# Gated attention and two projections on one core: carries by pairs of runs, run ends copied by ScalarE, and another order at a tile's end

## The chip, the cores and the metric

The program runs on one core of a Trainium2 chip. Five engines work at once, each through its own list of instructions, and wait for one another by semaphores: TensorE (PE in the profile; its weight loads are PEld), VectorE (DVE), ScalarE (ACT), GpSimd (POOL), and SyncE (SP), which here issues all DMAs. The metric is the time on the device of one execution, in microseconds (us), taken as the median of several runs.

## The reference, cut to what matters

The first layer is a recurrence over 768 tokens for each of 4 x 8 heads of 48 channels. A complex state decays by a complex factor `a`, whose magnitude is first held to at most 0.999:

```python
mag = np.sqrt(a_re * a_re + a_im * a_im)
scale = np.minimum(mag, 0.999) / (mag + 1e-06)
a_re_n, a_im_n = (a_re * scale, a_im * scale)
for t in range(S):
    new_re = ar * S_re - ai * S_im          # ar, ai: a_re_n, a_im_n of token t
    new_im = ar * S_im + ai * S_re
    kv = np.einsum('bhd,bhe->bhde', k[:, :, t], v[:, :, t])
    S_re, S_im = (new_re + kv, new_im)
    y[:, :, t] = np.einsum('bhd,bhde->bhe', q[:, :, t], S_re)
```

Then `g = softplus(x @ w_in)`, `x2 = g @ w_out` (384 to 2048 to 384 channels), and last `((x2 @ w1) * (x2 @ w2)) @ w3 @ w_out2`. There are 3072 tokens, and everything is float32.

## The kernel before, in words

**Tiles.** The 3072 tokens are 8 tiles (`NT`) of 384 (`T`), two to a batch entry. Channels lie on the 128 partitions in 3 groups (`G`), so a tile of a channel quantity is 128x1152 (`GT`). The recurrence is written as attention: `p` is the running product of `a` from the start of the batch entry, q is multiplied by `p` and k by its inverse, and a tile's scores, mask, outputs and state are matmuls in 6 steps (`NG`: 3 chunks of 128 tokens by 2 halves of the heads).

**Preparing a tile** (the functions with `prep_` in their names) is VectorE's main work. ScalarE squares both parts of `a` (`prep_squares`), VectorE adds them (`prep_m2_`), and ScalarE makes an inverse root by a logarithm (`prep_log`), an exponential and a square (`prep_root`, `prep_root_square`; `prep_rsqrt` is both). VectorE sharpens the root (`prep_newton`), makes the scale (`prep_scale_start`, `prep_scale`) and applies it to the two parts of `a` (`prep_a`). The product is taken in two levels. The 384 tokens of a channel are 48 runs (`NR`) of 8 tokens (`RUN`). `prep_run` multiplies along all runs at once, 7 steps. `prep_carry_start` copies the runs' ends into `gp`, behind a 1 or the product handed on from the tile before, and `prep_carry` makes a running product over the 48 ends by doubling, with distances 1, 2, 4, 8, 16 and 32. Each of these steps is one complex product (`cmul`): two multiplications that write 2n elements, a drain, a subtraction and an addition of n elements, a drain. `prep_by` and `prep_p_` apply the carries; then come q, the inverse of p's squared magnitude (`prep_p2_`, `prep_inv_newton`) and the keys (`prep_keys`, `prep_keys_end`).

**High and low parts.** A float32 matmul is made of three matmuls with operands split in a high part (a copy by ScalarE in another format) and a low part (a subtraction by VectorE): `x1_high`/`x1_low` for the layer's input, `g_high`/`g_low` for the softplus.

**Slots.** The main loop is one slot n for each tile, with 8 rounds j (`NP1`), written out by hand for every engine. In round j of slot n:

- TensorE does `up(n, j+1)` (2 x 128 of the 2048 hidden channels, 18 matmuls), `scores(n+1, j)`, `down(n, j)` (18 matmuls) and `outputs(n+1, j)`, the attention steps for the next tile and only while j < 6. In round 6 it does `up(n+1, 0)` after `down(n, 6)`; `down(n, 7)` waits until round 0 of the next slot, behind `up(n+1, 1)`. `up(n+1, 0)` and the scores share the two banks `ps_ay`; the other `up` use `ps_p`.
- ScalarE does `softplus(n, j+1)` (absolute value, exponential, logarithm) and `g_high(n, j+1)`, with `y_out` (an attention output to SBUF), the key transposes (`k_by_tokens`) and pieces of preparation in between.
- VectorE does `mask_scores(n+1, j)`, `add_relu(n, j+1)`, which ends the softplus and frees its PSUM banks, and `g_low(n, j+1)`. Around them lie the pieces of preparation of tile n+2, from the tables `before_mask`, `after_mask` and `after_sum`, and at the end of the slot the first pieces of tile n+3 (`if nxt_prep`, slots 0 to 4).

The waits that matter here: `up(n, j+1)` waits for `add_relu(n, j)` (semaphore `p_sum`, the same banks); `scores(n+1, 0)` waits for `add_relu(n, 0)`, which frees `ps_ay`; `down(n, j)` waits for `g_low(n, j)`; `up(n+1, 0)` waits for `x1_low(n+1)`, which waits for `x1_high`, for the DMAs of the attention outputs, and so for the last `y_out`.

Before slot 0, tiles 0 and 1 are prepared on VectorE with nothing of a slot beside them, and the attention of tile 0 is done with the pieces of tile 1 between its steps (the list `between`). After slot 7 comes a stage of 289 us with little of VectorE in it.

## Time and profile before

| | us |
|---|---|
| median of 3 runs | 974.49 (972.68 to 975.05) |
| the profiled execution, its own time | 974.95 |
| its span, first to last instruction | 973.2 |
| TensorE busy | 914.6 (94%) |
| VectorE busy | 599.0 (62%) |
| ScalarE busy | 435.9 (45%) |
| slot 0 (from the first `up` to that of slot 1) | 84.32 |
| slots 1 to 5 | 71.33, 70.57, 70.97, 70.25, 71.00 |
| slots 6 and 7 | about 64 each |

A slot is read off TensorE: it begins where the first matmul into `ps_ay` by line 1347 starts, which is `up(n, 0)`. VectorE's 62% is a mean over stages that differ: in slots 1 to 5 it is busy for about 64 of 71 us, in the last stage for a fifth.

### The profile page before, as it was taken

Reading aid. Unit: us, or ns where it says so; the run is one execution under the profiler, and the core shown is the slowest. Engines: PE = TensorE matmul, PEld = TensorE weight load, DVE = VectorE, ACT = ScalarE, POOL = GpSimd, SP = SyncE. Lnnn points to the kernel's source line nnn. Section 1 sums busy time; section 2 is a strip of 40 time slices with the busy share of each in tenths; the row PEclk is TensorE's granted clock in tenths of the full one; section 3 lists DMA queues with packets and bytes.
Section 4 is the critical chain, followed back from the end, with each engine's and each line's share of the span. In section 5 each row is a group of like instructions: output and inputs, shape, how many; then the busy total and the mean of one; then the engine's idle time right before and its main releaser. Section 6 shows DMA issues by size and latency. Waiting matters only on the chain.

```text
span 973.2 us, 14349 instructions
## 1 busy us (share of the span) xinstructions
PE 914.6 (94%) x5352; PEld 806.3 (83%) x5352; DVE 599.0 (62%) x976; ACT 435.9 (45%) x619; POOL 70.5 (7%) x58
## 2 busy tenths in 40 slices
PE   4997749999999999999999999999999999999998
PEld 1555649989989899999899999999788888888887
DVE  4978888999898999899989733356121212121211
ACT  5264353674664664764864654587102020202011
POOL 0000000000000000000000000000222222222221
PEclk9999669999999999999999999999999999999999
DMA  9587291390570570570660540421101010101000
GB/s 335 186 245 220 66 217 59 126 218 24 149 205 14 158 196 13 158 198 14 186 168 13 166 95 9 168 79 40 35 1 65 1 65 0 65 0 65 0 33 33
DMA packets 97878, 99.50 MB, mean 102 GB/s; under 512 B 6928, under 2 KB 88848, under 8 KB 97808
## 3 DMA queue, kind: packets, MB, share of 16 engines
q1 hardware_dynamic: 97808, 98.59, 35.2%
q8 instruction: 41, 0.67, 0.3%
q14 instruction: 29, 0.24, 0.1%
HBM read 63.96 MB, written 29.88 MB: 96 GB/s over the span
## 4 chain that ended last, share of the span: by engine, by line
PE 71%; DVE 16%; ACT 4%; DVEq 3%; DMA 3%; issue 2%; SPq 1%; ACTq 0%
PE ps_p L1347 8%; PE ps L1347 8%; PE ps L1349 8%; PE ps L1348 8%; PE ps_p L1349 7%; PE ps_p L1348 7%; PE ps_ay L1409 4%; PE ps_p L1375 2%; DVE sp L1225 2%; PE ps_ay L1349 2%; PE ps_ay L1347 2%; PE ps_ay L1348 2%; DMA w3s<-in_w3t 2%; PE ps_k L1349 2%; PE ps_k L1347 2%
## 5 line engine op out<-in xcount | busy, mean ns | idle before, releaser
L1347 PE MATMUL ps<-g_h,wo_h 128*128 128x384 f32 x384 | 133.3, 347 | 2.3 <-DVE g_l L1232 2.3
L667 POOL TENSOR_TENSOR abl<-ab,abh 128x512 fp32r<-128x512 f32 x48 | 69.1, 1440 | 895.6 <-DVE abh L1330 895.6
L1349 PE MATMUL ps<-g_h,wo_l 128*128 128x384 f32 x384 | 129.4, 337 | 0.0
L1348 PE MATMUL ps<-g_l,wo_h 128*128 128x384 f32 x384 | 129.3, 337 | 0.0
L1347 PE MATMUL ps_p<-x1h,win_h 128*128 128x384 f32 x336 | 116.8, 348 | 5.8 <-DVE sp L1225 5.8
L1349 PE MATMUL ps_p<-x1h,win_l 128*128 128x384 f32 x336 | 112.7, 335 | 0.0
L1348 PE MATMUL ps_p<-x1l,win_h 128*128 128x384 f32 x336 | 112.5, 335 | 0.0
L1321 DVE TENSOR_TENSOR ab<-ps_ay,bc 128x512 f32<-128x512 f32 x24 | 16.6, 692 | 114.1 <-ACT bc L956 114.1
L776 ACT ACTIVATE sp<-ps_p 128x768 f32<-128x768 f32 (+1 forms) x63 | 46.1, 732 | 86.2 <-PE ps_p L1349 86.2
L789 ACT ACTIVATE g_h<-sp 128x768 fp32r<-128x768 f32 (+1 forms) x71 | 55.4, 780 | 64.4 <-DVE sp L1225 64.0
L1321 DVE TENSOR_TENSOR ab<-ps_p,bc 128x512 f32<-128x512 f32 x24 | 16.6, 692 | 103.2 <-ACT bc L956 103.2
L1225 DVE SCALAR_TENSOR_TENSOR sp<-ps_p,sp 128x768 f32<-128x768 f32 (+1 forms) x63 | 54.7, 868 | 34.8 <-ACT sp L782 31.8
L1347 PEld LDWEIGHTS ps<-g_h,wo_h 128*128 128x128 f32 x384 | 72.8, 189 | 4.0 <-DVE g_l L1232 3.9
L1232 DVE TENSOR_TENSOR g_l<-sp,g_h 128x768 fp32r<-128x768 f32 (+1 forms) x71 | 62.3, 878 | 18.9 <-ACT g_h L789 12.6
L1348 PEld LDWEIGHTS ps<-g_l,wo_h 128*128 128x128 f32 x384 | 72.8, 190 | 0.0
L1349 PEld LDWEIGHTS ps<-g_h,wo_l 128*128 128x128 f32 x384 | 72.6, 189 | 0.0
L1409 PE MATMUL ps_ay<-stq,stk 96*128 96x128 f32 x384 | 54.1, 286 | 19.3 <-DMA vt<-in_v 13.3
L1347 PEld LDWEIGHTS ps_p<-x1h,win_h 128*128 128x128 f32 x336 | 63.2, 188 | 9.4 <-DVE sp L1225 8.9
L956 ACT ACTIVATE bc<-ps_k 128x512 f32<-128x512 f32 x24 | 14.4, 598 | 123.6 <-PE ps_k L1349 123.6
L1409 PEld LDWEIGHTS ps_ay<-stq,stk 96*128 96x128 f32 x384 | 51.4, 200 | 21.1 <-issue 19.7
L956 ACT ACTIVATE bc<-ps_p 128x512 f32<-128x512 f32 x24 | 14.4, 598 | 118.2 <-PE ps_p L1349 118.2
L1348 PEld LDWEIGHTS ps_p<-x1l,win_h 128*128 128x128 f32 x336 | 63.2, 188 | 0.0
(167 smaller groups left out, 2028.7 us busy)
## 6 DMA issues: line engine op xcount, KB each, us to landing
qk_scr<-tt SPq DMA_DIRECT2D x16, 576.0 KB, 4.8
stq<-qk_scr SPq DMA_DIRECT2D x48, 192.0 KB, 4.8
qk_scr<-pp SPq DMA_DIRECT2D x16, 576.0 KB, 3.6
stk<-qk_scr SPq DMA_DIRECT2D x48, 192.0 KB, 4.5
an<-in_a_re SPq DMA_DIRECT2D x8, 576.0 KB, 4.0
an<-in_a_im SPq DMA_DIRECT2D x8, 576.0 KB, 5.2
qk<-in_q SPq DMA_DIRECT2D x8, 576.0 KB, 7.5
qk<-in_k SPq DMA_DIRECT2D x8, 576.0 KB, 9.0
```

Of the source, the lines that this page charges most:

```text
L667: tensor_tensor(abl[:, m % AR, :], ab[:, m % 2, :], abh[:, m % AR, :].bitcast(F32), ALU.subtract).then_inc(ab_lo, 1)
L776: act(buf, ps_u[j][:, us, 0:T], ACT.Abs)
L789: act(g_h[:, j % GR, us, :], sp[:, j % 2, us, :], ACT.Copy).then_inc(g_hi, us.stop - us.start)
L956: act(bc[:, m % 2, :], ps_ab[m % 2][1], ACT.Copy).then_inc(b_ev, 1)
L1225: ve.scalar_tensor_tensor(out=buf, in0=ps_u[j][:, us, 0:T], scalar=0.0, in1=buf, op0=ALU.max, op1=ALU.add)\
L1232: ve.tensor_tensor(g_l[:, j % GR, us, :], sp[:, j % 2, us, :], g_h[:, j % GR, us, :].bitcast(F32), ALU.subtract).then_inc(g_lo, us.stop - ...
L1321: ve.tensor_tensor(ab[:, m % 2, :], ps_ab[m % 2][0], bc[:, m % 2, :], ALU.mult).then_inc(ab_mul, 1)
L1347: mm(o, wh, xh, start=start, stop=False)
L1348: mm(o, wh, xl, start=False, stop=False)
L1349: return mm(o, wl, xh, start=False, stop=stop)
L1375: last = mm(ps_w34[mi], w3s[:, c, P * mi:P * (mi + 1)], wo2s[:, c, :], start=c == 0, stop=c == NM2 - 1)
L1409: last = mm(ps_a[:, h4, :], stk[0:D2, h, cs], stq[0:D2, h, cs], start=True, stop=True)
```

## The change

1. The running product over the 48 run ends goes by pairs. `prep_carry_in` multiplies each second end by the one ahead of it (24 pairs for each group), `prep_carry` doubles over the 24 pair products (distances 1, 2, 4, 8, 16), and `prep_carry_out` multiplies the pair products into the first elements of the next pairs. That is 7 complex products in place of 6, each over fewer elements, which lie 8 bytes apart.
2. For tiles 2 to 7 the three copies of run ends are done by ScalarE (`prep_ends`) in round 2, ahead of `softplus(n, 3)`. They wait for the last run step (`runs_made`), and VectorE waits for them (`ends_out`).
3. In rounds 0 to 3 pieces move: `prep_a(., 1)` behind the mask, one carry step from ahead of `add_relu` to behind it.
4. At the end of slots 0 to 4, ScalarE does `g_high(n, 6)` and the last `y_out` ahead of the squares of `a`, `softplus(n, 7)` ahead of the logarithm, and `g_high(n, 7)` ahead of the exponential and the square of the root. VectorE adds the squares (`m2`) after `x1_low`, does `newton`, `scale start` and `scale` in one piece behind `g_low(n, 7)`, and the first `prep_a` behind `g_low(n+1, 0)`.

```diff
+            def prep_ends(m):
+                carries = gp[:, :, :].rearrange("p c (g r) -> p c g r", g=G)
+                ends = an[:, :, :].rearrange("p c (g k i r) -> p c g k i r", g=G, i=RUN, r=CR)
+                most = (NCH - 1) * CR
+                eng.wait_ge(runs_made, m + 1 - IN_SLOTS)
+                for c in range(2):
+                    act(carries[:, c, :, 1:1 + most].rearrange("p g (k r) -> p g k r", r=CR),
+                        ends[:, c, :, 0:NCH - 1, RUN - 1, :], ACT.Copy)
+                act(carries[:, :, :, 1 + most:NR], ends[:, :, :, NCH - 1, RUN - 1, 0:CR - 1], ACT.Copy).then_inc(ends_out, 1)
...
+                    if has_prep and j == 2:
+                        prep_ends(n + 2)
...
-                        if nxt_prep and j == 5:
-                            prep_squares(n + 3)
                         g_high(n, j + 1, split)
                     elif j == NP1 - 2:
                         if nxt_prep:
-                            prep_log(n + 3)
-                            prep_root(n + 3)
+                            prep_squares(n + 3)
                         if nxt:
                             for part in range(2):
                                 y_loaded(n + 1, part)
                                 x1_high(n + 1, part)
+                        softplus(n, j + 1, split)
                         if nxt_prep:
-                            prep_root_square(n + 3)
-                        softplus(n, j + 1, split)
+                            prep_log(n + 3)
                         g_high(n, j + 1, split)
+                        if nxt_prep:
+                            prep_rsqrt(n + 3)
...
+            def prep_carry_in():
+                t = gp[:, :, :].rearrange("p c (a l) -> p c a l", l=2)
+                n = GC * CR // 2
...
             def prep_carry(s_):
-                w = NR - s_
+                w = NPAIR - s_
...
+            def prep_carry_out():
+                v = gp[:, :, :].rearrange("p c (g m l) -> p c g m l", g=G, l=2)[:, :, :, 1:, 0]
+                w = NPAIR - 1
...
-            before_mask = {0: steps("a", 1), 1: steps("run", 3, 4), 2: steps("run", 7) + ["ends"] + steps("carry", 1),
-                           3: steps("carry", 8, 16, 32), 4: by[3:] + ["p"], 5: []}
+            before_mask = {0: [], 1: steps("run", 3, 4), 2: steps("run", 7) + ["ends", "carry in"],
+                           3: steps("carry", 8, 16) + ["carry out"], 4: by[3:] + ["p"], 5: []}
...
                     if nxt_prep and j == 6:
-                        prep(n + 3, not even, ["newton"])
+                        prep(n + 3, not even, ["m2"])
                     if j < NP1 - 1:
                         add_relu(n, j + 1, split)
                     elif nxt:
-                        if nxt_prep:
-                            prep(n + 3, not even, ["scale"])
                         add_relu(n + 1, 0, False)
...
-                    if nxt_prep and j == 5:
-                        prep(n + 3, not even, ["m2"])
-                    if nxt_prep and j == 6:
-                        prep(n + 3, not even, ["scale start"])
                     if j < NP1 - 1:
                         g_low(n, j + 1, split)
                         if has_prep and j == 5:
                             prep(n + 2, even, ["keys end"])
+                        if nxt_prep and j == 6:
+                            prep(n + 3, not even, ["newton", "scale start", "scale"])
                     elif nxt:
+                        g_low(n + 1, 0, False)
                         if nxt_prep:
                             prep(n + 3, not even, steps("a", 0))
-                        g_low(n + 1, 0, False)
```

VectorE at the end of slot 2 before, from `x1_low(3)` on; the `sp<-ps_p` is `add_relu(2, 7)`, the `sp<-ps_ay` is `add_relu(3, 0)`:

```order
L1155 TENSOR_TENSOR x1l<-x1raw,x1h 128x3x256 [waits x1_hi]
L1155 TENSOR_TENSOR x1l<-x1raw,x1h 128x3x128 [waits x1_hi]
L999 SCALAR_TENSOR_TENSOR tr<-te,tt 128x1152 [waits prep_rs]
L1002 SCALAR_TENSOR_TENSOR te<-tr,te 128x1152
L1225 SCALAR_TENSOR_TENSOR sp<-ps_p,sp 128x768 [waits sp_log]
L1008 TENSOR_SCALAR tr<-te 128x1152
L1232 TENSOR_TENSOR g_l<-sp,g_h 128x768 [waits g_hi]
L1012 SCALAR_TENSOR_TENSOR tr<-te,tr 128x1152
L1225 SCALAR_TENSOR_TENSOR sp<-ps_ay,sp 128x768 [waits sp_log]
L1017 SCALAR_TENSOR_TENSOR an<-an,tr 128x1152
L1232 TENSOR_TENSOR g_l<-sp,g_h 128x768 [waits g_hi]
```

The same place in the changed kernel; its first `te<-te` is `m2`:

```order
L1200 TENSOR_TENSOR x1l<-x1raw,x1h 128x3x256 [waits x1_hi]
L1200 TENSOR_TENSOR x1l<-x1raw,x1h 128x3x128 [waits x1_hi]
L1011 TENSOR_TENSOR te<-te 128x1152 [waits prep_sq]
L1270 SCALAR_TENSOR_TENSOR sp<-ps_p,sp 128x768 [waits sp_log]
L1277 TENSOR_TENSOR g_l<-sp,g_h 128x768 [waits g_hi]
L1018 SCALAR_TENSOR_TENSOR tr<-te,tt 128x1152 [waits prep_rs]
L1021 SCALAR_TENSOR_TENSOR te<-tr,te 128x1152
L1027 TENSOR_SCALAR tr<-te 128x1152
L1031 SCALAR_TENSOR_TENSOR tr<-te,tr 128x1152
L1270 SCALAR_TENSOR_TENSOR sp<-ps_ay,sp 128x768 [waits sp_log]
L1277 TENSOR_TENSOR g_l<-sp,g_h 128x768 [waits g_hi]
L1036 SCALAR_TENSOR_TENSOR an<-an,tr 128x1152
```

`m2` has come into this stretch, and the whole of newton and scale now stands between `g_low(2, 7)` and `add_relu(3, 0)`.

ScalarE at the same place before, from `softplus(2, 6)`'s last operation to the absolute value of `softplus(3, 0)`:

```order
L702 ACTIVATE te,stats<-an 128x1152 [waits te_free,a_ld]
L702 ACTIVATE te,stats<-an 128x1152
L789 ACTIVATE g_h<-sp 128x768 [waits p_sum,g_free]
L765 ACTIVATE ys<-ps_ay 112x256 [waits y_wr3,yz_mm]
L707 ACTIVATE te<-te 128x1152 [waits prep_m2]
L711 ACTIVATE te<-te 128x1152
L746 ACTIVATE x1h<-x1raw 128x3x256 [waits y_wr3,y_wr2,p_mm,y_wr1,y_wr0]
L746 ACTIVATE x1h<-x1raw 128x3x128 [waits y_wr5,y_wr4]
L718 ACTIVATE tt<-te 128x1152 [waits q_wr]
L776 ACTIVATE sp<-ps_p 128x768 [waits p_mm,g_lo]
L780 ACTIVATE sp<-sp 128x768
L782 ACTIVATE sp<-sp 128x768
```

In the changed kernel, from the last `y_out` on:

```order
L781 ACTIVATE ys<-ps_ay 112x256 [waits y_wr3,yz_mm]
L707 ACTIVATE te,stats<-an 128x1152 [waits te_free,a_ld]
L707 ACTIVATE te,stats<-an 128x1152
L762 ACTIVATE x1h<-x1raw 128x3x256 [waits y_wr3,y_wr2,p_mm,y_wr1,y_wr0]
L762 ACTIVATE x1h<-x1raw 128x3x128 [waits y_wr5,y_wr4]
L792 ACTIVATE sp<-ps_p 128x768 [waits p_mm,g_lo]
L796 ACTIVATE sp<-sp 128x768
L798 ACTIVATE sp<-sp 128x768
L712 ACTIVATE te<-te 128x1152 [waits prep_m2]
L805 ACTIVATE g_h<-sp 128x768 [waits p_sum,g_free]
L716 ACTIVATE te<-te 128x1152
L723 ACTIVATE tt<-te 128x1152 [waits q_wr]
```

The softplus and both high parts have moved ahead, and the logarithm, exponential and square of the root have moved behind them.

## Rows read from the trace of the kernel before

**Rows 1.** Waits of TensorE: in total, times, longest, in us.
```profile
PE ps_ay L1347 <- DVE x1l L1155: 9.0, 6, 6.4
...
PE ps_p L1347 <- DVE sp L1225: 5.8, 11, 0.6
...
PE ps L1347 <- DVE g_l L1232: 2.3, 5, 0.5
```

**Rows 2.** Slot 3: stretch, length, busy PE, PEld, DVE, ACT, POOL, granted clock, DMA, GB/s.
```profile
343.78:414.75 70.97, 69.18 (x489) 65.32 (x489) 64.24 (x104) 44.47 (x64) 0.00 (x0) 1.00 0.47 127
```

**Rows 3.** TensorE in order of time, slots 2 and 3: start, duration, idle before.
```profile
327.03 0.44 PE L1347 MATMUL ps_p<-x1h,win_h 128*128 128x384 f32 x1 [0.63 <-DVE sp L1225]
...
339.93 0.44 PE L1347 MATMUL ps<-g_h,wo_h 128*128 128x384 f32 x1 [0.49 <-DVE g_l L1232]
...
343.78 0.45 PE L1347 MATMUL ps_ay<-x1h,win_h 128*128 128x384 f32 x1 [0.44 <-DVE x1l L1155]
...
347.78 0.44 PE L1347 MATMUL ps_p<-x1h,win_h 128*128 128x384 f32 x1 [0.60 <-DVE sp L1225]
...
354.15 1.05 PE L1409 MATMUL ps_ay<-stq,stk 96*128 96x128 f32 x8
...
355.31 0.42 PE L1347 MATMUL ps<-g_h,wo_h 128*128 128x384 f32 x1
...
359.90 0.42 PE L1347 MATMUL ps_p<-x1h,win_h 128*128 128x384 f32 x1
```

**Rows 4.** VectorE in order of time, end of slot 2, start of slot 3.
```profile
337.40 1.36 DVE L992 TENSOR_TENSOR te<-te 128x1152 f32<-128x1152 f32 x1
...
339.80 2.55 DVE L1099 TENSOR_TENSOR pp<-pp,tr 128x2304 f32<-128x2304 f32 x1
342.30 1.43 DVE L1155 TENSOR_TENSOR x1l<-x1raw,x1h 128x768 fp32r<-128x768 f32 x2
343.83 1.36 DVE L999 SCALAR_TENSOR_TENSOR tr<-te,tt 128x1152 f32<-128x1152 f32 x1
...
351.32 0.96 DVE L1225 SCALAR_TENSOR_TENSOR sp<-ps_ay,sp 128x768 f32<-128x768 f32 x1 [0.31 <-ACT sp L782]
352.20 1.35 DVE L1017 SCALAR_TENSOR_TENSOR an<-an,tr 128x1152 f32<-128x1152 f32 x1
353.69 0.96 DVE L1232 TENSOR_TENSOR g_l<-sp,g_h 128x768 fp32r<-128x768 f32 x1
...
358.16 0.96 DVE L1225 SCALAR_TENSOR_TENSOR sp<-ps_p,sp 128x768 f32<-128x768 f32 x1
```

**Rows 5.** ScalarE in order of time, the same place.
```profile
337.27 0.83 ACT L789 ACTIVATE g_h<-sp 128x768 fp32r<-128x768 f32 x1
...
340.02 1.17 ACT L711 ACTIVATE te<-te 128x1152 f32<-128x1152 f32 x1
341.42 1.26 ACT L746 ACTIVATE x1h<-x1raw 128x768 fp32r<-128x768 f32 x2 [0.22 <-issue]
...
345.42 0.85 ACT L782 ACTIVATE sp<-sp 128x768 f32<-128x768 f32 x1
```

**Rows 6.** Groups of instructions by shape: busy us, mean ns.
```profile
L983 DVE TENSOR_TENSOR ms<-gp 128x282 f32<-128x282 f32 x8 | 3.6, 454 | 0.6
...
L986 DVE TENSOR_TENSOR gp<-ms 128x141 f32<-128x141 f32 x8 | 2.5, 306 | 0.6
...
L1036 DVE COPY gp<-an 128x96 f32<-128x96 f32 x16 | 2.8, 218 | 0.0
...
L738 ACT ACTIVATE stats<-te 128x3 f32<-128x3 f32 x8 | 1.7, 207 | 0.5
```

**Rows 7.** Before slot 0: TensorE's wait, and its granted clock (PEclk) in two stretches.
```profile
97.53 2.05 PE L1409 MATMUL ps_ay<-stq,stk 96*128 96x128 f32 x8 [4.17 <-DVE am L1183]
...
15.00:93.00 78.00, 69.79 (x279) 41.91 (x278) 65.35 (x126) 33.24 (x40) 0.00 (x0) 1.00 0.78 247
...
97.40:107.50 10.10, 9.97 (x64) 9.14 (x64) 7.08 (x18) 1.37 (x3) 0.00 (x0) 0.50 0.06 14
```

More of the change, by code:

```diff
@@ L31 @@
 CR = CT // RUN
+IN_SLOTS = 2
+NPAIR = NR // 2
 GC = G * NCH
@@ L195, in build @@
         end_ev = sem("end_ev")
+        runs_made = sem("runs_made")
+        ends_out = sem("ends_out")
         te_free = sem("te_free")
@@ L986, in cmul @@
                 ve.tensor_tensor(out_r, m1[:, 0], m2[:, 1], ALU.subtract)
-                ve.tensor_tensor(out_i, m1[:, 1], m2[:, 0], ALU.add)
+                last = ve.tensor_tensor(out_i, m1[:, 1], m2[:, 0], ALU.add)
                 eng.drain()
+                return last
             def prep_m2_(m):
@@ L1018, in prep_a, with prep_run @@
                 eng.drain()
-            def prep_run(i):
-                cmul(runs[:, 0, :, i, :], runs[:, 1, :, i, :], runs[:, :, :, i - 1, :],
+            def prep_run(m, i):
+                last = cmul(runs[:, 0, :, i, :], runs[:, 1, :, i, :], runs[:, :, :, i - 1, :],
                      runs[:, 0:1, :, i, :].to_broadcast([P, 2, GC, CR]), runs[:, 1:2, :, i, :].to_broadcast([P, 2, GC, CR]),
@@ L1025, in prep_run, with prep_carry_start @@
                      ms[:, 2 * GC * CR:4 * GC * CR].rearrange("p (c a r) -> p c a r", c=2, a=GC))
-            def prep_carry_start(even):
+                if i == RUN - 1 and m >= IN_SLOTS:
+                    last.then_inc(runs_made, 1)
+            def prep_carry_start(m, even):
                 if even:
@@ L1032, in prep_carry_start @@
                     ve.tensor_copy(carries[:, :, :, 0:1], car[:, :, :].unsqueeze(3))
-                ends = an[:, :, :].rearrange("p c (g k i r) -> p c g k i r", g=G, i=RUN, r=CR)
-                most = (NCH - 1) * CR
-                for c in range(2):
-                    ve.tensor_copy(carries[:, c, :, 1:1 + most].rearrange("p g (k r) -> p g k r", r=CR),
-                                   ends[:, c, :, 0:NCH - 1, RUN - 1, :])
-                ve.tensor_copy(carries[:, :, :, 1 + most:NR], ends[:, :, :, NCH - 1, RUN - 1, 0:CR - 1])
@@ L1039, in prep_carry_start @@
-                eng.drain()
+                if m < IN_SLOTS:
+                    ends = an[:, :, :].rearrange("p c (g k i r) -> p c g k i r", g=G, i=RUN, r=CR)
+                    most = (NCH - 1) * CR
+                    for c in range(2):
+                        ve.tensor_copy(carries[:, c, :, 1:1 + most].rearrange("p g (k r) -> p g k r", r=CR),
+                                       ends[:, c, :, 0:NCH - 1, RUN - 1, :])
+                    ve.tensor_copy(carries[:, :, :, 1 + most:NR], ends[:, :, :, NCH - 1, RUN - 1, 0:CR - 1])
+                else:
+                    eng.wait_ge(ends_out, m + 1 - IN_SLOTS)
@@ L1115, in prep @@
                     elif piece == "ends":
-                        prep_carry_start(even)
+                        prep_carry_start(m, even)
                     elif piece == "p":
@@ L1194, in _ @@
             prep(0, True, ["m2", "newton", "scale start", "scale"] + steps("a", 0, 1) + steps("run", 1, 2, 3, 4, 5, 6, 7) +
-                 ["ends"] + steps("carry", 1) + steps("carry", 2, 4) + steps("carry", 8) + steps("carry", 16, 32) + by +
+                 ["ends", "carry in"] + steps("carry", 1, 2, 4, 8, 16) + ["carry out"] + by +
                  ["p", ("q", 0), ("q", 1), "p2", "inverse", "keys"], first=True)
@@ L1200, in _ @@
             mask_scores(0, 0)
-            between = [steps("run", 6), steps("run", 7), ["ends"] + steps("carry", 1), steps("carry", 2, 4), [], steps("carry", 8),
-                       steps("carry", 16, 32), [], by[:1], by[1:2], by[2:3], by[3:] + ["p"]]
+            between = [steps("run", 6), steps("run", 7), ["ends", "carry in"], steps("carry", 1, 2), [], steps("carry", 4, 8),
+                       steps("carry", 16) + ["carry out"], [], by[:1], by[1:2], by[2:3], by[3:] + ["p"]]
             for i in range(NG):
```

25 lines of the change are left out of this document (19 added, 6 removed).

## The prediction, written before the changed kernel was run

> **What bounds the kernel now.** I read TensorE's waits first, then the busy time by slots, then the three compute engines in order of time around the end of a slot. In slot 3 TensorE is busy 69.18 of 70.97 us and VectorE 64.24, with a pause at most of its drains on top [rows 2]. So TensorE sets the time, at the full clock, and VectorE follows it with a few us to spare in each slot. What TensorE loses in the slots is little and lies in few places [rows 1]: 5 waits of about 0.5 us for a low part of the softplus (2.3 us in all), 6 waits for `x1_low`, of which one of 6.4 us lies before slot 0 and the five at slot ends make 2.6 us, and 11 waits of at most 0.6 us for `add_relu` (5.8 us): five at the first matmul of `up(n+1, 1)`, about 2.9 us, and six in rounds 4 and 5, the other 2.9 us. In slot 2 the reader sees one of each kind: 0.63 at 327.03, 0.49 at 339.93, 0.44 at 343.78, 0.60 at 347.78 [rows 3]. Whatever the change takes out of these is gained in full; whatever it adds on TensorE's list is lost in full. The most it can gain in the slots is thus about 10.7 us.
>
> **The slot's end, up to `up(n+1, 1)`.** I follow the end of slot 2, in the times of the trace, and start where nothing has changed yet, at TensorE's free time behind `up(2, 7)`: 339.93 - 0.49 = 339.44 [rows 3].
> `g_high(2, 6)` loses the squares ahead of it (it ran at 337.27 to 338.10 [rows 5]) and `g_low(2, 6)` loses `m2` (337.40 + 1.36 [rows 4]); `g_low` then ends near 338.4. `down(2, 6)` starts at 339.44: 0.49 gained.
> The last `y_out` moves ahead of the squares, and VectorE is free of `keys end` at 338.3 + 2.5 = 340.8 instead of 342.30 [rows 4]. ScalarE does the squares (two passes like the exponential's 1.17, so 2.3 us) while the output's DMA is under way, then `x1_high`, 1.26 us [rows 5], from about 339.5 to 340.8. So `x1_low` runs 340.8 to 342.2 and `up(3, 0)` starts when TensorE is free, 343.78 - 0.44 - 0.49 = 342.85: 0.44 gained.
> `softplus(2, 7)` no longer stands behind the root's square. It starts near 340.8, takes three passes of at most 0.85 [rows 5], and `add_relu(2, 7)` comes behind `m2`, 343.8 to 344.7. `up(3, 1)` starts at 347.78 - 0.60 - 0.93 = 346.25: 0.60 gained.
> Over the five ends that is 2.3 + 2.6 + 2.9 = 7.8 us.
>
> **What is late next.** `m2` now ends at 342.2 + 1.4 = 343.6, and behind it lies one serial chain through both engines. ScalarE's logarithm 343.7 to 344.8, `g_high(2, 7)` to 345.7 (0.83 [rows 5]), exponential to 346.9, square to 348.2 (1.17 each plus a drain); only then VectorE's newton, which has waited since `g_low(2, 7)` ended at 346.6. Newton takes 2 x 1.44, scale start about 0.8 and scale 1.43 (1.36 plus a drain, as 343.83 shows [rows 4]), to 353.45. `add_relu(3, 0)` stands behind them and ends at 354.4, against 351.32 + 0.96 = 352.28 before [rows 4]. Before, two of these steps stood ahead of `add_relu(2, 7)` and the others filled single waits.
> Three waits of TensorE follow from it. First, `scores(3+1, 0)` needs the bank that `add_relu(3, 0)` frees. TensorE gets there at 346.25 + (354.15 - 347.78) = 352.6 [rows 3] and waits to 354.4: 1.8 us. Second, `g_high(3, 0)` and `g_low(3, 0)` run behind `add_relu(3, 0)` (0.1 + 0.85 + 0.1 + 0.96), to 356.4; TensorE has done scores and transposes at 354.4 + 1.16 = 355.6 [rows 3]: 0.8 us. Third, `add_relu(3, 1)`. From the start of `g_low(3, 0)` VectorE has the 358.16 - 353.69 = 4.47 us of before and the first `prep_a` on top, 353.69 - 352.20 = 1.49 [rows 4]; from 355.45 this gives 361.4, and an end at 362.3. TensorE is at `up(3, 2)` at 356.4 + (359.90 - 355.31) = 361.0: 1.3 us. At the start of an even slot the attention step has the state's matmuls and is longer by about 0.4, so the third wait is 0.9.
> Over the five starts: 5 x (1.8 + 0.8) + 3 x 1.3 + 2 x 0.9 = 18.7 us.
>
> **The carries.** A step on n elements has two multiplications over 2n elements and two operations over n; 282 elements take 454 ns and 141 take 306 [rows 6], so an element costs 1.05 ns and an operation 157 ns whatever its size. Before, n is 141, 138, 132, 120, 96, 48 in 6 steps: 6 x 4 x 0.157 + 6 x 675 x 0.00105 = 8.0 us. After, 72, 69, 66, 60, 48, 24, 69 in 7 steps: 7 x 4 x 0.157 + 6 x 408 x 0.00105 = 7.0. Two operations follow each other a little sooner than their durations say and a drain adds as much, so I take 1.0 us of VectorE's time saved for each tile. No row shows an operand whose elements lie 8 bytes apart. If that is free, the price is nothing; if each such element cost twice, it would be 2448 x 0.00105 = 2.6 us a tile, the other end. I take nothing, since what changes is neither the count of elements nor their type.
> The Trainium skill (SBUF — State Buffer, "Door 1: The DMA port swizzle") says that lines of 16 bytes give full bandwidth when at least two accesses hit each, so four-byte elements at a distance of two are still free. No row here shows it; by it the sum stays, against it the carries turn from a gain of 1.0 into a loss of 1.6 us a tile.
> The run ends cost VectorE three copies, 0.6 us by 0.2 each [rows 6]. On ScalarE each takes at least the 207 ns of its smallest copy [rows 6] and follows run 7 directly, with a semaphore each way; VectorE has nothing but the start element to do meanwhile. The wait is at least 0.3 (copies overlapping) and at most 1.1 us (three of 0.28 and two passings of 0.1). I take 0.8: a loss of 0.2, no gain.
> The Trainium skill (ScalarE: Activation LUTs, "Rules for kernel authors") budgets about 0.3 us for an activation plus 0.83 ns an element. The 207 ns row is below that. By the page three copies would take 1.1 us and the loss would be 0.7 a tile.
> So VectorE wins about 0.8 us a tile in rounds 2 and 3, where TensorE doesn't wait for it now. It tells only in rounds 4 and 5, where the wait of 0.63 at 327.03 stands [rows 3]. Against it stands a cushion that goes: now `add_relu(3, 1)` ends at 359.12 [rows 4] and `up(3, 2)` starts at 359.90 [rows 3], 0.8 us later, and that is 0 once `up` waits for it. The two cancel; at the start of an even slot the longer attention step makes the cushion 1.2, so I add 0.3 at each of two, 0.6 us. In slot 0, where nothing is late yet, a wait of 0.3 goes (of the 2.9 in rounds 4 and 5).
> Before slot 0 the carries of tile 0 lie under TensorE's weight preparation and give nothing. Those of tile 1 stand in part ahead of a mask for which TensorE waits 4.17 us until 97.53 [rows 7]: three steps (141, 138, 132) become three (72, 69, 66), 4.4 us become 3.1, and all that follows starts 1.3 us earlier.
>
> **The sum**, against the profiled execution's own 974.95: -7.8 - 0.3 - 1.3 + 18.7 + 0.6 = +9.9, so 984.9 us; the median shown is 974.49, half a us lower.
>
> **Rivals.**
> Faster, 965 us: TensorE's waits at the ends go and none comes. This needs the chain squares, `m2`, logarithm, exponential, square to be through by the time `g_low(2, 7)` ends, so that newton and scale are done 1.8 us earlier. Then 974.95 - 7.8 - 0.3 - 1.3 = 965.5. For it: VectorE's own work from `x1_low` to `add_relu(3, 0)` without its waits would end at 350.6 + 0.96, before TensorE is there at 352.6. Against: each step of the chain waits for the one before by a semaphore, and their durations have rows.
> No change, about 975 us: half of the three waits is real, because VectorE comes to `x1_low` earlier than I think (`x1_high` waits only for the DMAs), 974.95 - 9.4 + 9.4. Against: `keys end` holds VectorE to 340.8.
> Slower by more, about 1000 us: three waits of 1.8, 0.8 and 1.3 us within 10 us let the granted clock fall to the lower level at each start. For it: the clock was at 0.50 in 97.40 to 107.50, behind the wait of 4.17 us, after 1.00 in 15 to 93 [rows 7]. Against: no wait here is half as long. Its price, if about 3 us of TensorE's work are lost at each of five starts, is 15 us on top of mine.
> The change doesn't do what it says: its run ends are not moved off the path but turned into a wait. That is in my sum already.
>
> **How the numbers follow.** Mine 0.76, slower by clock or by the 8-byte distance 0.05, faster 0.10, no change 0.09. A difference under 0.3% (2.9 us) can't be told from none. My case's own range is 979 to 991: a term off by half in each of the three waits makes 9 us down at most, and the distance of elements, at its upper end, several us up; a TensorE clock that does not fall at 97 us would save up to half of the 10.1 us that it is low there [rows 7]. The range that holds 8 in 10 reaches from 976 to 991. Faster 0.10, same 0.10, slower 0.80.
>
> **What would show it.** Right: in each of slots 1 to 5 three waits of TensorE within 10 us of `up(n, 1)`, at scores for `add_relu` (about 1.8), at `down` for `g_low` (0.8), at `up(n, 2)` for `add_relu` (1 or so), and on VectorE 1.5 us of waiting ahead of newton for ScalarE's square; no wait at `down(n, 6)` and `up(n+1, 0)`; about 0.7 us of waiting for the run ends. Slots 1 to 4 some 2 to 3 us longer. Wrong: newton directly behind `g_low(n, 7)`, scores without a wait, slots of 69 us; or multiplications over 144 elements spaced 8 bytes at much over 310 ns.

## The result

The changed kernel takes 994.51 us (median of 4 runs, 992.9 to 996.79), the kernel before 973.92 in the same runs: ratio 1.021, interval 1.0193 to 1.0227. It is slower by 20.6 us. The prediction was 984.9 us with a range of 976 to 991: the right sign, half the size, and outside the range.

Lengths of the slots, from `up(n, 0)` to `up(n+1, 0)`, in the two profiled executions (the changed order stands at the end of slots 0 to 4 and so tells at the start of slots 1 to 5):

| us | slot 0 begins at | slot 0 | 1 | 2 | 3 | 4 | 5 | span |
|---|---|---|---|---|---|---|---|---|
| before | 117.56 | 84.32 | 71.33 | 70.57 | 70.97 | 70.25 | 69.55 | 973.2 |
| after | 119.85 | 82.72 | 74.00 | 74.81 | 74.26 | 74.85 | 75.10 | 993.8 |

Slots 1 to 5 are 20.4 us longer, slot 0 is 1.6 shorter, and what lies ahead of it is 2.3 longer. The rest of the program is the same within 0.5 us. In the table on the kernel before, the 71.00 us for slot 5 is wrong: it took 69.55. Slots 6 and 7 took 66.9 and 62.7 us, not about 64 each.

In the comparisons below, a single execution that came out far longer than all the others of its kernel (one of the kernel before, two of the last experiment) is left out of the ratio.

TensorE in order of time in the changed kernel, from the end of slot 2 to the second `up` of slot 3; columns are start, duration, line, tiles, and in brackets the idle time before and what ended it:

```profile
343.63 0.44 PE L1388 MATMUL ps_p<-x1h,win_h 128*128 128x384 f32 x1 [0.54 <-DVE sp L1270]
...
351.38 0.44 PE L1388 MATMUL ps_ay<-x1h,win_h 128*128 128x384 f32 x1 [1.23 <-DVE x1l L1200]
...
364.39 1.13 PE L1450 MATMUL ps_ay<-stq,stk 96*128 96x128 f32 x8 [3.37 <-DVE sp L1270]
...
366.21 0.66 PE L1388 MATMUL ps<-g_h,wo_h 128*128 128x384 f32 x1 [0.36 <-ACT x1raw L861]
...
367.31 0.52 PE L1388 MATMUL ps<-g_h,wo_h 128*128 128x384 f32 x1
...
372.25 0.42 PE L1388 MATMUL ps_p<-x1h,win_h 128*128 128x384 f32 x1
```

Beside [rows 3]: the waits at `down(2, 6)` and `up(3, 1)` are gone, as forecast. The one at `up(3, 0)` has grown from 0.44 to 1.23. The scores wait 3.37 us for `add_relu(3, 0)`, where 1.8 was forecast; the five such waits are 2.82 to 3.38. Behind it the same matmul takes 0.52 to 0.66 us, where 0.42 is shown before: the engine is at its lower clock. From `up(3, 0)` to `up(3, 2)` pass 20.87 us; before, 359.90 - 343.78 = 16.12 [rows 3].

The granted clock in slots 2 and 3 and in two short stretches within them; columns are as in [rows 2], the last but two being the clock's share of full:

```profile
276.57:351.38 74.81, 69.14 (x482) 65.62 (x481) 62.83 (x108) 43.34 (x62) 0.00 (x0) 0.98 0.47 125
351.38:425.64 74.26, 70.35 (x488) 66.96 (x489) 62.96 (x106) 45.10 (x68) 0.00 (x0) 0.98 0.42 114
...
365.90:369.40 3.50, 3.19 (x10) 3.22 (x11) 3.38 (x4) 3.00 (x6) 0.00 (x0) 0.51 0.49 174
437.60:444.50 6.90, 6.48 (x25) 6.51 (x26) 5.26 (x8) 4.86 (x8) 0.00 (x0) 0.51 0.84 269
```

Before, the clock was 1.00 from slot 1 on. Now it is at half, which is 1.2 GHz, for 3.4 us at the waits for scores of slots 1 to 3, and for 6.8 us at those of slots 4 and 5. The falls begin close to the end of the wait: 0.2 to 1.7 us behind it in slots 1 to 3, and 0.4 and 0.8 us ahead of it in slots 4 and 5.

VectorE in the same stretch of time, beside [rows 4]:

```profile
344.99 0.96 DVE L1277 TENSOR_TENSOR g_l<-sp,g_h 128x768 fp32r<-128x768 f32 x1
345.86 2.55 DVE L1140 TENSOR_TENSOR pp<-pp,tr 128x2304 f32<-128x2304 f32 x1
348.33 0.95 DVE L1200 TENSOR_TENSOR x1l<-x1raw,x1h 128x768 fp32r<-128x768 f32 x1
350.76 0.56 DVE L1200 TENSOR_TENSOR x1l<-x1raw,x1h 128x384 fp32r<-128x384 f32 x1 [1.48 <-ACT x1h L762]
351.24 1.35 DVE L1011 TENSOR_TENSOR te<-te 128x1152 f32<-128x1152 f32 x1
353.36 0.96 DVE L1270 SCALAR_TENSOR_TENSOR sp<-ps_p,sp 128x768 f32<-128x768 f32 x1 [0.77 <-ACT sp L798]
355.38 0.96 DVE L1277 TENSOR_TENSOR g_l<-sp,g_h 128x768 fp32r<-128x768 f32 x1 [1.06 <-ACT g_h L805]
357.87 1.36 DVE L1018 SCALAR_TENSOR_TENSOR tr<-te,tt 128x1152 f32<-128x1152 f32 x1 [1.53 <-ACT tt L723]
...
363.07 0.96 DVE L1270 SCALAR_TENSOR_TENSOR sp<-ps_ay,sp 128x768 f32<-128x768 f32 x1
365.09 0.96 DVE L1277 TENSOR_TENSOR g_l<-sp,g_h 128x768 fp32r<-128x768 f32 x1 [1.06 <-ACT g_h L805]
...
371.00 0.96 DVE L1270 SCALAR_TENSOR_TENSOR sp<-ps_p,sp 128x768 f32<-128x768 f32 x1
```

There are five waits for ScalarE, 5.9 us in all. Three are as forecast: for `g_high(2, 7)` (1.06), for the square of the root (1.53), for `g_high(3, 0)` (1.06). Two were not in the sum: the second part of `x1_low` waits 1.48, and `add_relu(2, 7)` waits 0.77 for its softplus. Both have one cause, on ScalarE:

```profile
344.45 0.36 ACT L781 ACTIVATE ys<-ps_ay 112x256 f32<-112x256 f32 x1
...
347.14 0.85 ACT L762 ACTIVATE x1h<-x1raw 128x768 fp32r<-128x768 f32 x1
350.21 0.52 ACT L762 ACTIVATE x1h<-x1raw 128x384 fp32r<-128x384 f32 x1 [2.22 <-DMA x1raw<-ys]
350.64 0.79 ACT L792 ACTIVATE sp<-ps_p 128x768 f32<-128x768 f32 x1
```

The last attention output is ready at 344.81 and lands only at 350.1. The DMA queue shows what is ahead of it, on SyncE:

```profile
341.99 0.84 SPq L429 DMA_DIRECT2D stq<-qk_scr  x2
342.88 0.47 SPq L398 DMA_DIRECT2D vt<-in_v  x1
343.40 0.94 SPq L429 DMA_DIRECT2D stq<-qk_scr  x2
344.38 0.47 SPq L398 DMA_DIRECT2D vt<-in_v  x1
344.90 1.31 SPq L443 DMA_DIRECT2D x1raw<-ys  x2
```

Its two DMAs (`x1raw<-ys`) are issued at once, but directly behind six loads of 192 KB each, of which the last lands at 349.70; the second of the two, issued at 345.59, lands at 350.13. Before, `y_out` stood behind the squares, and that left the loads more time:

```profile
336.29 0.47 SPq L393 DMA_DIRECT2D vt<-in_v  x1
338.40 1.32 SPq L438 DMA_DIRECT2D x1raw<-ys  x2
```

There the last load lands at 341.03 and the output, whose second DMA is issued at 339.09, at 341.38: 2.3 us from issue to landing, against 4.5 now.

### The profile page after: what moved, and what is told of

It reads as the page before. It is cut to its first block, busy times and chain, and to the rows that moved or that the text cites. A ratio compares the mean times of both kernels' runs of the same rounds, so it can differ in the third digit from the quotient of the medians.

```text
span 993.8 us, 14397 instructions
## 1 busy us (share of the span) xinstructions
PE 926.7 (93%) x5352; PEld 819.5 (82%) x5352; DVE 588.3 (59%) x990; ACT 439.3 (44%) x637; POOL 70.5 (7%) x58
## 4 chain that ended last, share of the span: by engine, by line
PE 68%; DVE 14%; ACT 5%; DMA 5%; DVEq 3%; issue 2%; SPq 1%; ACTq 1%
PE ps L1388 7%; PE ps L1389 7%; PE ps L1390 7%; PE ps_p L1388 7%; PE ps_p L1389 7%; PE ps_p L1390 7%; PE ps_ay L1450 4%; DVE sp L1270 3%; PE ps_p L1416 2%; PE ps_ay L1388 2%; PE ps_ay L1389 2%; PE ps_ay L1390 2%; DMA w3s<-in_w3t 2%; DMA x1raw<-ys 2%; PE ps_k L1482 2%
## 5 line engine op out<-in xcount | busy, mean ns | idle before, releaser
L1388 PE MATMUL ps<-g_h,wo_h 128*128 128x384 f32 x384 | 136.3, 355 | 0.7 <-ACT x1raw L861 0.7
L1390 PE MATMUL ps<-g_h,wo_l 128*128 128x384 f32 x384 | 132.2, 344 | 0.0
L1389 PE MATMUL ps<-g_l,wo_h 128*128 128x384 f32 x384 | 132.0, 344 | 0.0
L1450 PE MATMUL ps_ay<-stq,stk 96*128 96x128 f32 x384 | 57.0, 296 | 33.5 <-DVE sp L1270 16.0
L1450 PEld LDWEIGHTS ps_ay<-stq,stk 96*128 96x128 f32 x384 | 53.4, 208 | 36.7 <-issue 35.3
L1270 DVE SCALAR_TENSOR_TENSOR sp<-ps_p,sp 128x768 f32<-128x768 f32 (+1 forms) x63 | 54.7, 868 | 39.9 <-ACT sp L798 37.4
L1388 PEld LDWEIGHTS ps<-g_h,wo_h 128*128 128x128 f32 x384 | 75.6, 197 | 1.1 <-DVE g_l L1277 1.0
L1389 PEld LDWEIGHTS ps<-g_l,wo_h 128*128 128x128 f32 x384 | 75.4, 196 | 0.0
L1390 PEld LDWEIGHTS ps<-g_h,wo_l 128*128 128x128 f32 x384 | 74.8, 195 | 0.0
```

The source lines that it names most:

```text
L1270: ve.scalar_tensor_tensor(out=buf, in0=ps_u[j][:, us, 0:T], scalar=0.0, in1=buf, op0=ALU.max, op1=ALU.add)\
L1388: mm(o, wh, xh, start=start, stop=False)
L1389: mm(o, wh, xl, start=False, stop=False)
L1390: return mm(o, wl, xh, start=False, stop=stop)
L1450: last = mm(ps_a[:, h4, :], stk[0:D2, h, cs], stq[0:D2, h, cs], start=True, stop=True)
```

## The experiments

Each is run beside the kernel before; the ratio has a 95% interval. "Filler" means extra matmuls whose product nobody reads; no experiment leaves work out. Some cuts below are in outline: brackets and comments in them are words, not code.

**Which part costs.** First the carries by pairs alone:

```diff
-IN_SLOTS = 2
+IN_SLOTS = NT + 1        # VectorE copies the run ends of all tiles
-                    if has_prep and j == 2:
-                        prep_ends(n + 2)
```
with `prep_a(., 1)` ahead of the mask and the slot's end as before.

> Only the carries by pairs: VectorE still copies the run ends, and the slot's end is as before. Theory (the loss lies at the slots' ends, the carries are a small gain): 1.3 us before slot 0 and a wait of 0.3 in slot 0 go, the gaps at the slots' ends stay, so 972 us or a little less, ratio 0.997 to 0.999. Rival (seven short complex products cost more than six long ones, or the start of the program falls into the lower clock more often): 974 to 977 us.

Measured: 973.78 us, ratio 0.9996 (0.9979 to 1.0014). No difference can be told; the forecast of 0.997 to 0.999 lies for the most part inside the interval, and so does a part of the rival's range. Then the changed kernel with only the slot's end put back:

```diff
-            prep_squares(n + 3)              # ScalarE, round 6
+            prep_log(n + 3); prep_root(n + 3)
...
-            prep(n + 3, not even, ["newton", "scale start", "scale"])   # VectorE, behind g_low(n, 7)
+            (each of them where it was, round 5 to 7)
```

> The changed kernel with the end of the slot put back on ScalarE and VectorE (squares, m2, logarithm, newton, scale and the first part of a where they were); pairs, run ends by ScalarE and the moves in rounds 0 to 3 stay. Theory: 971 to 974 us, no wait of TensorE for scores at a slot's start, clock 1.00 from slot 1 on. Rival (the run ends on ScalarE or prep_a behind the mask carry part of the 20 us): 978 us or more.

Measured: 976.45 us, ratio 1.0021 (1.0005 to 1.0037). Its slots 1 to 5 are 71.21, 70.38, 71.22, 70.47 and 70.16 us, with clock 1.00, and there is no wait for scores: the slots are as forecast. The time is 2 us above the forecast and above the kernel before. Those 2 us are not in slots 1 to 4, which are 283.3 us together against 283.1. They go with the clock: six of the ten executions had a mean granted clock of 0.976 or 0.977 and took 976.4 to 977.5 us; the four at 0.979 to 0.984, among them the profiled one, took 972.6 to 975.5. In the profiled one all falls lie ahead of slot 1. Last the new end alone, on the kernel before:

```diff
+            (the changed kernel's rounds 5 to 7 on ScalarE and VectorE)
```

> The kernel before with the new end of the slot alone; carries with six distances, run ends by VectorE. Theory: all of the loss is here, 994 to 998 us, five waits of about 3.4 us for scores and the lower clock behind each. Rival (the loss needs the later rounds too): under 988 us.

Measured: 996.63 us, ratio 1.0229 (1.0196 to 1.0261). The whole loss is in the order at the slot's end. The 2 us over the changed kernel can't be told from none, since the intervals overlap.

**The clock.** 17 matmuls stand in TensorE's wait for scores:

```diff
                 if i == 0 and not first:
+                    if 2 <= m < NT - 1:
+                        eng.wait_ge(kt_ev, states(m, 0))
+                        eng.wait_ge(s_new, states(m, 0))
+                        for _ in range(17):
+                            mm(ps_k[:, 0:T], win_h[:, 0, 0:P], x1h[:, 0, :], start=True, stop=True)
                     eng.wait_ge(p_sum, after(m - 1, 0) + 2)
```

> The changed kernel with 17 extra matmuls of 384 columns (2.9 us at the full clock, their product is never read) on TensorE ahead of its wait for add_relu(n+1, 0) at the start of slots 1 to 5, so that TensorE works through a wait of 3.4 us. Theory (TensorE's wait lets the granted clock fall, and the fall costs 8 to 11 us beside the waits): clock 1.00 in slots 1 to 5, time 984 to 987 us. Rival (the clock falls for another reason, or the 9 us of TensorE's busy time that came on top are not on the path): 993 to 996 us.

Measured: 987.84 us, ratio 1.0133 (1.0096 to 1.0171), a little above the forecast. The clock is 1.00 in slots 1 to 5; slots 1 and 2:

```profile
201.29:275.32 74.03, 72.02 (x506) 68.46 (x506) 62.94 (x106) 44.71 (x68) 0.00 (x0) 1.00 0.46 122
275.32:348.92 73.60, 70.81 (x498) 67.17 (x497) 62.84 (x108) 43.24 (x62) 0.00 (x0) 1.00 0.46 124
```

85 more matmuls make the kernel 6.7 us faster than the changed one by the medians. Of this, slots 1 to 5 show 4.7 us between the two profiled executions; another 1.5 us lie ahead of slot 0, where the two kernels are the same, and are no effect of the filler. From `up(n, 0)` to `up(n, 2)`, where the falls were:

| us | slot 1 | 2 | 3 | 4 | 5 |
|---|---|---|---|---|---|
| the changed kernel | 20.62 | 20.96 | 20.87 | 21.66 | 21.66 |
| length of its fall of the clock | 3.4 | 3.4 | 3.4 | 6.8 | 6.8 |
| with filler | 20.63 | 20.40 | 20.63 | 20.34 | 20.53 |

So part of what the lower clock took is shown to be on the path: 0 to 0.6 us for a fall of 3.4 us here, 1.1 to 1.3 for one of 6.8, and 3.2 in all. The rest of the 4.7 lies at the ends of slots 2 and 4, where the last attention output landed sooner in this execution. With the first wait filled, the second and the third can be seen at the full clock:

```profile
363.76 0.41 PE L1389 MATMUL ps<-g_h,wo_h 128*128 128x384 f32 x1 [0.64 <-ACT x1raw L862]
...
369.55 0.44 PE L1389 MATMUL ps_p<-x1h,win_h 128*128 128x384 f32 x1 [1.05 <-DVE sp L1271]
```

The third, 1.05 (0.61 to 1.05 over the five slots), was forecast at 1.3 in odd slots and 0.9 in even ones. The second, 0.64 (0.47 to 0.64) against 0.8, ends by ScalarE's `x2_out` (`x1raw`), not by `g_low`: I had not listed that wait of `down(n, 0)`.

**The late landing.** The output's DMAs are issued ahead of the loads:

```diff
+                if att:
+                    store_y(n + 1, NG - 1)
                 if prep:
                     wait(yz_mm, NG * n + NG + 4)
                     for c in range(2):
                         stack_q(n + 2, c)
                         load_v(n + 2, c)
-                if att:
-                    store_y(n + 1, NG - 1)
```

> The changed kernel with the last attention output's DMAs issued ahead of the loads of stq and vt for tile n+2 on SyncE, instead of behind them. Theory (the last output lands late because it queues behind these loads, 5.3 us of waiting of ScalarE in five slots, and the chain m2, logarithm, exponential, square starts that much later): ScalarE's wait for x1raw goes, the waits for scores shrink by 0.5 to 2 us each, 986 to 991 us. Rival (the loads of stq and vt, later by 4 us, become what scores wait for, or the landing is late for another reason): 994 us or more.

Measured: 989.86 us, ratio 1.0164 (1.0139 to 1.0188). ScalarE's waits for `x1raw`, five and 5.3 us in the changed kernel, are no longer there; the scores wait 2.70 to 2.78 us; `up(n, 0)` waits nowhere in slots 1 to 5. TensorE's waits from `up(n, 0)` to `up(n, 2)` make 13.6 us over the five slots, against 18.7 in the changed kernel. The landing cost the changed kernel 4.7 us by the medians. That none of it is the clock's is not shown: the clock fell in all five slots here too (3.4 us in two, 6.8 in three), and the experiment that was to part the two, below, could not.

VectorE's `add_relu(3, 0)` and TensorE's scores in this kernel:

```profile
357.85 0.96 DVE L1270 SCALAR_TENSOR_TENSOR sp<-ps_ay,sp 128x768 f32<-128x768 f32 x1
...
359.17 2.05 PE L1450 MATMUL ps_ay<-stq,stk 96*128 96x128 f32 x8 [2.71 <-DVE sp L1270]
```

Of the 3.37 us that were forecast as 1.8, 0.65 was thus the landing. The other 0.9: the scores start 0.36 us after `add_relu` has ended (359.17 against 358.81), where the forecast had nothing; counted from `up(3, 0)`, `add_relu(3, 0)` ends 0.3 us later than forecast and TensorE comes 0.2 us sooner.

**What is the path at a slot's start.** Scale start and scale behind `add_relu(n+1, 0)` and `g_low(n+1, 0)`:

```diff
-                            prep(n + 3, not even, ["newton", "scale start", "scale"])
+                            prep(n + 3, not even, ["newton"])
...
                         g_low(n + 1, 0, False)
                         if nxt_prep:
-                            prep(n + 3, not even, steps("a", 0))
+                            prep(n + 3, not even, ["scale start", "scale"] + steps("a", 0))
```

> The changed kernel with scale start and scale moved behind add_relu(n+1, 0) and g_low(n+1, 0) on VectorE, ahead of the first part of a; nothing else. Theory (VectorE's own list up to add_relu(n+1, 1), with its four waits for ScalarE, is the path; the wait for scores is only where it shows): the wait for scores falls from 3.4 to about 1.2 us and the clock stays at 1.00, but up(n, 2) comes no earlier than with the filler: 984 to 989 us. Rival (the wait for scores is lost time by itself): 974 to 980 us.

Measured: 997.52 us, ratio 1.0253 (1.0232 to 1.0274), 3 us slower than the changed kernel; the time was forecast wrongly, and it is outside the rival's range too. TensorE in slot 3 of this kernel:

```profile
347.51 0.44 PE L1388 MATMUL ps_ay<-x1h,win_h 128*128 128x384 f32 x1 [0.68 <-DVE x1l L1200]
...
358.27 1.13 PE L1450 MATMUL ps_ay<-stq,stk 96*128 96x128 f32 x8 [1.09 <-DVE sp L1270]
...
360.09 0.41 PE L1388 MATMUL ps<-g_h,wo_h 128*128 128x384 f32 x1 [0.36 <-ACT x1raw L861]
...
364.37 0.65 PE L1476 MATMUL ps_ay<-am,vt 128*48 128x128 f32 x8 [0.92 <-DVE am L1228]
...
368.15 0.44 PE L1388 MATMUL ps_p<-x1h,win_h 128*128 128x384 f32 x1 [2.33 <-DVE sp L1270]
...
368.89 0.52 PE L1388 MATMUL ps_p<-x1h,win_h 128*128 128x384 f32 x1
```

The mechanism held: the wait for scores is 1.09, and the lost time has moved to three other waits. `up(3, 2)` starts 368.15 - 347.51 = 20.64 us after `up(3, 0)`, against 20.87 in the changed kernel and 369.55 - 348.92 = 20.63 with the filler. VectorE's list with its waits sets this time, wherever TensorE stands meanwhile. What failed is the clock: it fell for 3.4 us here too. In slots 2 to 5 the fall begins between 0.6 us ahead of the start of `up(n, 2)` and 0.8 behind it, and so lies over work in which TensorE is the path again. In the changed kernel most of a fall behind the scores lies in time that TensorE would have waited anyway. From `up(n, 2)` to the slot's end pass 54.7 to 55.0 us in slots 2 to 5 here and 53.2 to 53.9 there; slot 3 is 75.61 us here and 74.26 there. In slot 1 the fall comes at 211.6, behind waits of 1.11 us at 209.44 and 0.36 us at 211.26 and ahead of `up(1, 2)`, and the slot is as long as the changed kernel's, 74.01 us against 74.00.

**The program's start.** Fillers in the three long waits ahead of and in slot 0, on the kernel before:

```diff
+            def busy(place):
+                for _ in range(FILLS[place]):
+                    mm(ps_2[:, 0, 0:T], win_h[:, 0, 0:P], win_h[:, 1, 0:T], start=True, stop=True)
             def scores(m, i, first=False):
+                if first and i == 4:
+                    eng.wait_ge(raw_lo, BY_PE)
+                    busy("mask")                      # 20
+                if m == 1 and i == 0:
+                    busy("stack")                     # 70
...
+            busy("x1")                                # 30
             eng.wait_ge(raw_lo, 8)
```

> The kernel before with extra matmuls (products never read) in TensorE's three long waits before and in slot 0: 20 ahead of scores of step 4 of tile 0, 30 ahead of up(0, 0), 70 ahead of scores of step 0 of tile 1. Theory (the lower clock in 97 to 145 us costs time that is on the path): clock 1.00 there, 967 to 971 us and a smaller spread. Rival (VectorE and the DMAs set the time there, the clock doesn't matter): 973 to 975 us; slower if the extra work is itself late.

Measured: 972.13 us, ratio 0.9982 (0.9970 to 0.9993): 1.8 us faster; the forecast was 3 to 7. A fall of 6.8 us stays, from 107.0 us, at a wait of 1.91 us that ends at 107.73. The same on the pairs of the first experiment, with 14 in place of 20:

> Carries by pairs alone (run ends by VectorE, old slot's end) with the same extra matmuls at the start, 14 in place of 20 at the first place. Theory (the 1.3 us of the pairs before slot 0 are real, and were lost in the clock's falls there): 1 to 2 us under the same without pairs, 965 to 970 us. Rival: no difference between the two.

Measured: 970.46 us, ratio 0.9968 (0.9957 to 0.9980). The medians differ by 1.7 us in favour of the pairs, the size that was forecast for them; the intervals overlap, so this is a hint and no proof. And with run ends by ScalarE and the moves of rounds 0 to 3 (the second experiment with the same fillers):

> Pairs, run ends by ScalarE and the moves in rounds 0 to 3, old slot's end, with the extra matmuls at the start. To be read beside the same without run ends by ScalarE and without the moves (970.5). Theory (the ends on ScalarE are as long a wait on VectorE as the copies were, and the moves cost nothing): 970 to 972 us. Rival: they give 0.6 us of VectorE's time a tile, 968 us or less.

Measured: 971.30 us, ratio 0.9975 (0.9961 to 0.9988), not to be told from the one before. Run ends by ScalarE bring nothing that can be measured. VectorE in slot 1 of the changed kernel shows why, at the first pair product:

```profile
236.16 0.31 DVE L1001 TENSOR_TENSOR ms<-gp 128x144 f32<-128x144 f32 x1 [0.49 <-ACT gp L738]
```

The wait is 0.49 or 0.54 us for each of the six tiles, and the copies that it stands for took 0.6.

**The order's own price.** The changed kernel with both kinds of filler, so that TensorE rarely idles:

> The changed kernel with extra matmuls both at the start (14, 30, 70) and in the waits for scores (17 each): TensorE never idles for long, so that what is left is the order's own price. Theory: clock 1.00 throughout, 983 to 985.5 us, 14 us over the same with the old slot's end; slots 1 to 5 near 73.6 us. Rival (the filler hid part of an idle wait or itself delays): under 980 or over 988.

Measured: 986.72 us, ratio 1.0131 (1.0113 to 1.0148). Its slots 1 to 5 are 74.05, 73.79, 74.02, 73.22 and 74.08 us, all at clock 1.00. The time is above the forecast range and below the rival's. Against the same kernel with the old slot's end and the start's fillers (971.30) the new order costs 15.4 us, a little over the forecast of 14. In the two profiled executions slots 1 to 5 together are 369.16 and 353.11 us; in the changed kernel they are 373.02 and before 352.67.

**With the output's DMAs first as well**, the move of the fifth experiment:

> The changed kernel with the extra matmuls at both places and the last attention output's DMAs ahead of the loads of stq and vt. Theory (the output's landing delays the chain by about 5 us in five slots): 3 to 5 us less than without the move, 979 to 982 us. Rival (the 4.6 us that the move gave without fillers were the clock's): less than 1.5 us.

Measured: 992.27 us, ratio 1.0202 (1.0172 to 1.0231), 5.6 us slower than without the move and 10 us above the forecast. Its four executions spread from 988.8 to 996.6; the profiled one is the fastest. TensorE at the start of slot 3:

```profile
355.05 4.62 PE L1456 MATMUL ps_k<-x1h,win_h 128*128 128x384 f32 x17 [2.20 <-issue]
```

The fillers stand behind the scores' waits for stq, stk and vt, and these now land late: TensorE waits 2.2 us first (1.7 to 2.6 in the five slots) and then does filler that nothing hides, about 3 us at the full clock and 4.6 here, where the clock falls at 356.4. So this says nothing on the theory, and the rival, that the move's gain was the clock's, stands untested. It does show what the move costs where nothing hides it: the loads for the next tile come 1.7 to 2.6 us too late.

**A better version.** Pairs, fillers at the start, and one operation moved at the old slot's end:

```diff
                     if nxt_prep and j == 6:
-                        prep(n + 3, not even, ["newton"])
+                        prep(n + 3, not even, ["newton start"])    # its first operation
                     ...add_relu(n, 7)...
-                        prep(n + 3, not even, ["scale start"])
+                        prep(n + 3, not even, ["newton end"])      # its second
...
-                            prep(n + 3, not even, ["scale"])
+                            prep(n + 3, not even, ["scale start", "scale"])
```

> Pairs alone with the extra matmuls at the start, and one move at the old slot's end: newton's second operation goes behind add_relu(n, 7), and scale start to the next round ahead of scale. Before, add_relu(n, 7) started 0.5 us after its softplus was ready, because newton's two operations stood ahead of it. Theory: add_relu(n, 7) starts 0.4 us sooner, the wait of 0.6 at up(n+1, 1) falls to 0.2, five times: 968 to 969 us. Rival (the next of VectorE's steps, g_low(n, 7) or scale, is late by as much as was gained): 970 to 971 us.

Measured: 969.84 us, ratio 0.9955 (0.9941 to 0.9968). It beats both kernels. Against 970.46 it can't be told apart. TensorE at the starts of slots 1, 3 and 5:

```profile
199.69 0.44 PE L1399 MATMUL ps_p<-x1h,win_h 128*128 128x384 f32 x1 [0.44 <-DVE sp L1277]
...
207.63 0.44 PE L1399 MATMUL ps<-g_h,wo_h 128*128 128x384 f32 x1 [0.21 <-ACT x1raw L862]
...
340.69 0.44 PE L1399 MATMUL ps_p<-x1h,win_h 128*128 128x384 f32 x1 [0.17 <-DVE sp L1277]
...
348.63 0.44 PE L1399 MATMUL ps<-g_h,wo_h 128*128 128x384 f32 x1 [0.19 <-ACT x1raw L862]
...
482.18 0.44 PE L1399 MATMUL ps_p<-x1h,win_h 128*128 128x384 f32 x1 [0.65 <-DVE sp L1277]
```

The wait of 0.6 is gone or smaller in slots 1 to 4 and not in 5, and a new one of 0.2 stands at `down(n+1, 0)`. The time lies between the forecast and the rival. Slots 1 to 5 together are 352.3 us, against 352.4 without the move: it brought nothing, and the gain over the kernel before is that of the pairs and the fillers.

## Why the prediction was wrong

The sum was +9.9 us: -7.8 for the waits at the ends, -0.3 in slot 0, -1.3 before slot 0, +18.7 for three new waits at each start, +0.6 in rounds 4 and 5. Measured: +20.6. Two steps failed by about as much each, the clock that was put at nothing and the size of the new waits.

- **The mechanism was right.** Newton and scale behind `g_low(n, 7)`, held up by a chain of logarithm, high part, exponential and square, delay `add_relu(n+1, 0)` and everything to `up(n+1, 2)`. Undoing that order gives all but about 2 us back (976.45), doing it alone costs all of it (996.63).
- **The clock was the first step that failed.** I gave the rival "slower by clock" 0.05 with the 8-byte distance, because "no wait here is half as long" as the one of 4.17 us in [rows 7], and put 0 into the sum. The waits for scores became 2.8 to 3.4 us and the clock fell at each. In the profiled executions the slots 1 to 5 are 4.7 us longer than with these waits filled, 3.2 of them where the falls were, and 3.9 us longer than with both kinds of filler; the medians differ by 6.7 (994.51 to 987.84). The argument compared the forecast wait with a single row and took what was not seen for excluded. The rival's own price, 15 us on top, was two to four times what was measured.
- **The new waits were mis-sized.** The order's price at full clock is 15.4 us; the corresponding terms, -7.8 + 18.7 + 0.6, make 11.5. The wait for scores was 1.8 in the sum, 9.0 for the five, and took 16.0. About 1 us a slot is the landing of the last attention output (5.3 us of ScalarE's waiting in five slots; 4.7 us by experiment, with the clock not held apart). I had `x1_high` run from 339.5, counting only what stands ahead of it on ScalarE. `y_out` moved on SyncE's queue as well, to directly behind the loads. Another 0.36 us a slot is the time from the end of `add_relu` to the first scores, for which the sum had nothing; it is in the 16.0 us and not in the 15.4, where filler runs in these waits. The gains at the ends came as forecast except at `up(n, 0)` in slots 3 and 5, where 1.23 and 0.69 us of waiting stand because of the landing.
- **The second and third waits** were near: with the first one filled, 0.64 (for another releaser) and 1.05, forecast 0.8 and 1.3.
- **Run ends on ScalarE**: forecast as a wait of 0.8 us and a loss of 0.2 a tile. The wait was 0.49 to 0.54, as long as the copies within 0.1, and no difference was measured.
- **Operands 8 bytes apart**: a multiplication over 144 such elements takes 0.31 us, as a subtraction over 141 adjacent ones does (306 ns [rows 6]). They are free, and by this row the trace agrees with the rule of the Trainium skill (SBUF — State Buffer, "Door 1: The DMA port swizzle") that was cited. The pairs save VectorE 1.2 us of busy time in slot 3 (64.24 to 63.05), where 1.0 was forecast.
- **The start.** The mask wait fell from 4.17 to 2.88 us, the 1.3 us forecast; the same 2.88 or 2.87 stands in every trace with the pairs and no filler there, and 4.15 in the one without pairs. It did not reach the end: slot 0 began 2.3 us later. Of this, 1.6 us were lost ahead of 75.14, before any work that the change touches: TensorE waited 2.68 us for a load of weights until 23.75, where it had waited 2.19, and the clock fell for 3.4 us at 24.6. That is no part of the change. In five of the fourteen traces this wait was 2.40 to 2.86 us and the clock fell there; in nine it was 1.29 to 2.34 us and it did not. Another 2.0 us were lost behind the mask: the clock is at half from 96.3 for 27.3 us, against 10.2 and 6.8 us in two pieces before (a later fall of 17.1 us is in both). With the waits filled the pairs stand 1.7 us ahead, which is not clear of the noise.

Together, by place in the profiled executions: in slots 1 to 5, 16.1 us for the order, 3.9 for the clock at it, and 0.4 for the pairs, the run ends and the moves of rounds 0 to 3, which make the 20.4 measured; outside of them +2.3, -1.6 and -0.5. Each of these parts is a difference of two single traces. By medians, 15.4 for the order, 6.7 for filling the waits and -1.7 for the pairs make 20.4 of 20.6; each is good to about 1 us or worse, and part of the 6.7 is the start's clock, which varies from run to run. How much the clock alone took thus stays open between 3 and 7 us.

## What to carry to other kernels

Where one engine is busy nearly all of a stage and a second, busy for 90% of it, follows closely, count the second engine's waits, not its work: here VectorE had 1.2 to 1.4 us less to do after the change and 4 to 6 us more of waiting in each of slots 1 to 5, and that was the time. A wait that a reordering adds on TensorE should be priced twice, once as itself and once for a lower clock around it, and the second price is real only as far as TensorE is the path while the clock is low. A step that is moved also moves its DMAs in the queue: here they landed behind what had been issued just before them.
